# Attention loop: phase rounding on ScalarE, state decays on GpSimd, near scores on four tiles, and 44 small products ahead of TensorE's loop

### What does this kernel compute?

```python
mag = np.sqrt(a_re * a_re + a_im * a_im)
scale = np.minimum(mag, 0.999) / (mag + 1e-06)
a_re_n, a_im_n = (a_re * scale, a_im * scale)
for t in range(S):                                   # S = 768, B, H, D = 4, 8, 48
    ar, ai = (a_re_n[:, :, t, :, None], a_im_n[:, :, t, :, None])
    new_re = ar * S_re - ai * S_im
    new_im = ar * S_im + ai * S_re
    kv = np.einsum('bhd,bhe->bhde', k[:, :, t], v[:, :, t])
    S_re, S_im = (new_re + kv, new_im)
    y[:, :, t] = np.einsum('bhd,bhde->bhe', q[:, :, t], S_re)
# then: tokens routed to 8 experts of 384, h = max(x @ w1, 0) @ w2
# then: (x @ w_a) * (x @ w_b) @ w_out
```

### Which lines change?

- The rounding of the phase in the loop goes from VectorE to ScalarE (an Identity activation with the large number as bias); VectorE then takes the number off and subtracts the unrounded phase in one operation, with the sign turned round, and the sines and the carried last row are negated to match.
- The products of the state with its decay go from VectorE to GpSimd, into two buffers instead of one; the switch between sequences (`going_on`) moves into VectorE's second addition. The second step of the even block is placed after the second half of the scaling.
- `gram_near` makes 32x32 tiles at four tile positions in place of 64x64 at two.
- 44 products of 8x8 are issued by TensorE once, ahead of the loop, and their result is not used.

```diff
 def decay_first / decay_second, new on GpSimd:
+            def decay_first(g, u):
+                pool.wait_ge(s["stepped"], after("stepped", g, 2, back=1))
+                pool.wait_ge(s["spans_made"], after("spans_made", g, 2))
+                pool.sem_inc(r_pass, 1)
+                nc.gpsimd.tensor_tensor(decayed[:, 0, :, :], state[:, u, 0, :, :], tot(u, 0), ALU.mult
+                                        ).then_inc(s["decayed"], 1)
+
+            def decay_second(g, u):
+                pool.wait_ge(s["stepped"], after("stepped", g, 1))
+                pool.sem_inc(r_pass, 1)
+                nc.gpsimd.tensor_tensor(decayed[:, 1, :, :], state[:, u, 1, :, :], tot(u, 1), ALU.mult
+                                        ).then_inc(s["decayed"], 1)
 GpSimd's body:
-                if pre:
-                    queries_and_keys(*pre, m1)
+                if late[1] == 1:
+                    decay_second(*late)
+                decay_qk(*pre, 0)
+                rotate(*pre, m1, 0)
+                if late[1] == 0:
+                    decay_second(*late)
+                decay_qk(*pre, 1)
+                rotate(*pre, m1, 1)
+                decay_first(*mid)
                 if u == 0:
                     pool.wait_ge(s["twice_made"], after("twice_made", m3))
                 if u == 1:
                     pool.wait_ge(s["log_made"], after("log_made", m2))
...
 ScalarE:
+            def whole_turns(m, i):
+                act.wait_ge(s["summed"], after("summed", m, i + 1))
+                nc.scalar.activation(turns[:], ps_e1[:, 0:HD], ACT.Identity, bias=to_whole[:, 0:1]
+                                     ).then_inc(s["turns_made"], 1)
...
-                if mid:
-                    copy_turned(mid[0], 1)
+                copy_turned(mid[0], 1)
+                if u is not None:
+                    whole_turns(m2, u)
...
 TensorE:
-                    for j in range(0, P, C):
-                        ts = slice(j, j + C)
-                        mm = nc.tensor.matmul(ps_s[ts, h * C:h * C + C], kd[:, h, ts], qd[:, h, ts],
+                    for j in range(0, P, TILE):
+                        ts = slice(j, j + TILE)
+                        at = h * C + j % C
+                        mm = nc.tensor.matmul(ps_s[ts, at:at + TILE], kd[:, h, ts], qd[:, h, ts],
                                               start=True, stop=True, tile_position=(0, j))
...
+            def fill_lines(products):
+                for _ in range(products):
+                    nc.tensor.matmul(ps_u[0:W0, 0, 0:W0], tri_half[:, 0:W0], tri_half[:, 0:W0], start=True, stop=True)
...
                 sum_spans(0, 0, 1)
+                fill_lines(LINE_FILL)
                 keep_running(FIRST_RUN)
...
 VectorE:
             def first_step(g, u):
-                nc.vector.tensor_tensor(decayed[:], state[:, u, 0, :, :], tot(u, 0), ALU.mult
-                                        ).then_inc(s["decayed"], 1)
                 dve.wait_ge(s["decayed"], after("decayed", g, 1))
                 dve.wait_ge(s["added"], after("added", g))
-                nc.vector.tensor_tensor(in_banks(state[:, u, 1, :, :]), in_banks(decayed[:]), new(0), ALU.add
+                nc.vector.tensor_tensor(state[:, u, 1, :, :], decayed[:, 0, :, :], new(0), ALU.add
                                         ).then_inc(s["stepped"], 1)
...
-                dve.wait_ge(s["stepped"], after("stepped", g, 1))
-                nc.vector.scalar_tensor_tensor(decayed[:], state[:, u, 1, :, :], go, tot(u, 1), ALU.mult, ALU.mult
-                                               ).then_inc(s["decayed"], 1)
                 dve.wait_ge(s["decayed"], after("decayed", g, 2))
                 dve.wait_ge(s["y_summed"], after("y_summed", g, 1, back=1))
-                nc.vector.tensor_tensor(in_banks(state[:, 1 - u, 0, :, :]), in_banks(decayed[:]), new(1), ALU.add
-                                        ).then_inc(s["stepped"], 1)
+                nc.vector.scalar_tensor_tensor(state[:, 1 - u, 0, :, :], decayed[:, 1, :, :], go, new(1), ALU.mult, ALU.add
+                                               ).then_inc(s["stepped"], 1)
...
+            def reduce_phase(m, i):
+
+                dve.wait_ge(s["turns_made"], after("turns_made", m, i + 1))
+                dve.wait_ge(s["sines_made"], after("sines_made", m, 1, back=1))
+                nc.vector.scalar_tensor_tensor(phase[:, i, :], turns[:], ROUND, ps_e1[:, 0:HD], ALU.subtract, ALU.subtract
+                                               ).then_inc(s["reduced"], 1)
...
+                if late[1] == 0:
+                    first_step(*late)
                 if u == 0:
                     angle(m2)
-                if late and late[1] == 0:
-                    first_step(*late)
-                if late:
+                if late[1] == 1:
                     second_step(*late)
                 if u == 1:
                     square_sum(m4)
-                if mid:
-                    scale(*mid, 1)
+                scale(*mid, 1)
+                if late[1] == 0:
+                    second_step(*late)
                 if u is not None:
                     reduce_phase(m2, u)
```

More of the change, by code:

```diff
@@ L24 @@
 NJ = P // C
+TILE = 32
 W0 = 8
@@ L52 @@
 FIRST_RUN = 7
+LINE_FILL = 44
 BETWEEN_TILES = (2, 2, 1)
@@ L205, in attention @@
     eps = sb("eps", [P, 1])
+    to_whole = sb("to_whole", [P, 1])
     going_on = sb("going_on", [DK, G])
@@ L236, in first_constants @@
         select(pool, tri_half[:], [[1, P]], 0, -1)
-        step(pool, nc.gpsimd.memset(last_row[:], 1.0))
+        step(pool, nc.gpsimd.memset(last_row[:], -1.0))
         select(pool, last_row[:], [[0, P]], -(P - 1), 1)
@@ L281, in other_constants @@
     def other_constants(pool):
+        step(pool, nc.gpsimd.memset(to_whole[:], ROUND))
         step(pool, nc.gpsimd.memset(going_on[:], 1.0))
@@ L323, in attention @@
         state = sbi("state", [DK, 2, NJ, H, D])
-        decayed = sbi("decayed", [DK, H, D])
+        decayed = sbi("decayed", [DK, NJ, H, D])
         ysb = sbi("ysb", [P, 2, HD])
@@ L334, in attention @@
         ps_e1 = t["ps_r"]
+        by_head = ps_u[:].rearrange("p n (h x) -> p (n h) x", h=HH)
         per = {"turned": 2, "mids_summed": 1, "ends_summed": 1, "spans_summed": 2, "added": 1, "gram_near": 2,
@@ L518, in halves @@
             return bass.AP(rows.tensor, rows.offset, [part, head, [IM, 2], last])
+        tot = lambda u, j: span_dec[:, u, :, TOT_AT + j:TOT_AT + j + 1].broadcast_to([DK, H, D])
         def gpsimd_part(pool):
-            credit(pool, "qk_decayed", "rotated", "kxt_made", "wo_low")
+            credit(pool, "qk_decayed", "rotated", "kxt_made", "wo_low", "decayed")
             def decay_qk(g, u, hf):
@@ L593, in start @@
                 queries_and_keys(1, 1, 0)
+                decay_first(0, 0)
                 pool.wait_ge(s["ratio_made"], after("ratio_made", 2))
@@ L604, in body @@
                     pool.wait_ge(s["log_made"], after("log_made", m2))
[L605 to L608, removed]
+                pool.sem_inc(r_pass, 1)
+                keys_to_end(*pre)
+                if late[1] == 1:
                     split_wo_low(it)
             def finish():
+                decay_second(G - 2, 0)
+                decay_first(G - 1, 1)
                 split_wo_low(G // 2 - 1)
@@ L695, in half_sines @@
                 nc.scalar.activation(cos_sin[:, i, 0, :], phase[:, i, :], ACT.Abs).then_inc(first_abs, 1)
-                nc.scalar.activation(cos_sin[:, i, 1, :], phase[:, i, :], ACT.Sin, scale=TWO_PI)
+                nc.scalar.activation(cos_sin[:, i, 1, :], phase[:, i, :], ACT.Sin, scale=-TWO_PI)
                 act.wait_ge(first_abs, i + 1)
@@ L706, in sines @@
             def sines(m):
-                nc.scalar.activation(cos_sin[:, :, 1, :], phase[:], ACT.Sin, scale=TWO_PI)
+                nc.scalar.activation(cos_sin[:, :, 1, :], phase[:], ACT.Sin, scale=-TWO_PI)
             def cosines(m):
@@ L780, in start @@
                 sines(1)
+                act.wait_ge(const_made, 3)
             def body(late, mid, pre, prep):
@@ L901, in add_to_state @@
                 for h in heads(hf):
-                    mm = nc.tensor.matmul(ps_u[0:DK, h // HH, h % HH * NJ * D:(h % HH + 1) * NJ * D],
+                    mm = nc.tensor.matmul(by_head[0:DK, h, 0:NJ * D],
                                           kxt[:, u, h, :], vv[:, u, h, :, :].rearrange("p j d -> p (j d)"),
@@ L1124, in vector_part @@
         def vector_part(dve):
-            credit(dve, "q_scaled", "scaled8", "scaled16", "scaled32", "masked", "decayed", "stepped",
+            credit(dve, "q_scaled", "scaled8", "scaled16", "scaled32", "masked", "stepped",
                    "mag_squared", "den_made", "newton", "den_inverted", "twice_made", "log_made", "left_made",
@@ L1163, in scale @@
                                             ).then_inc(s[f"scaled{w}"], 1)
```

(26 more changed lines are left out.)

### Where does the old version spend its time?

How to read it: one execution, slowest core, us unless ns; L and a number is a source line. 1 busy time by engine, 2 the same in 40 slices (tenths; PEclk the granted TensorE clock), 3 DMA queues, 4 the chain that set the end, 5 groups by cost and what they waited for, 6 DMA issues and landing times.

```text
span 1117.3 us, 36418 instructions
## 1 busy us (share of the span) xinstructions
PE 1050.8 (94%) x14142; PEld 978.4 (88%) x14142; DVE 805.1 (72%) x1807; ACT 505.4 (45%) x955; POOL 437.0 (39%) x473
## 2 busy tenths in 40 slices
PE   4799999999999739899999999999999999999998
PEld 2588888888888628899999999999999999999998
DVE  6889999999998888856756856856765865864222
ACT  7777777777776323124224224224314323313322
POOL 6555566666556238314214213313303403402501
PEclk9999999999999859999999999999999999999999
DMA  6424444433443351130030030030030030030000
GB/s 135 85 62 92 92 92 90 86 81 83 90 92 81 120 160 63 30 135 1 21 134 0 21 134 0 21 127 7 21 116 18 21 113 21 21 113 21 17 5 22
DMA packets 163610, 73.74 MB, mean 66 GB/s; under 512 B 140016, under 2 KB 158192, under 8 KB 163568
## 3 DMA queue, kind: packets, MB, share of 16 engines
q1 hardware_dynamic: 160496, 63.73, 21.8%
q0 software_dynamic: 3072, 9.44, 2.6%
HBM read 63.71 MB, written 9.44 MB: 65 GB/s over the span
## 4 chain that ended last, share of the span: by engine, by line
PE 76%; DVE 11%; issue 6%; ACT 2%; DMA 2%; POOL 1%; DVEq 1%; SPq 0%; ACTq 0%; POOLq 0%
PE tb L2251 27%; PE acc L1867 8%; PE acc L1869 7%; PE acc L1868 7%; PE tb L1867 2%; PE tb L1869 2%; PE tb L1868 2%; PE ps_u L902 2%; DVE x L1162 2%; PE ps_t L858 2%; PE ps_s L928 1%; PE ps_s L917 1%; PE ps_y L961 1%; PE ps_r L1771 1%; POOL kxt L562 1%
## 5 line engine op out<-in xcount | busy, mean ns | idle before, releaser
L2062 ACT CAST ab_high<-ab 128x384 fp32r<-128x384 f32 x95 | 48.8, 514 | 220.7 <-DVE ab L2147 204.8
L2147 DVE TENSOR_TENSOR ab<-tb,a_sb 128x384 f32<-128x384 f32 x95 | 52.8, 556 | 97.4 <-PE tb L2251 92.1
L1915 POOL TENSOR_TENSOR w_low<-w1s,w_high 128x384 fp32r<-128x384 f32 x64 | 65.6, 1034 | 144.3 <-ACT w_high L2000 144.3
L1840 POOL DMA_INDIRECT xg<-x_rows,tok_next x24 | 24.9, 1038 | 213.6 <-issue 210.8
L2251 PE MATMUL tb<-x_high,wb_high 128*128 128x384 f32 x288 | 99.7, 346 | 0.0
L1867 PE MATMUL acc<-wo_high,ab_high 128*128 128x384 f32 x288 | 98.6, 342 | 0.1
L2052 ACT COPY a_sb<-tb 128x384 f32<-128x384 f32 x96 | 46.0, 479 | 116.4 <-PE tb L2251 116.4
L1869 PE MATMUL acc<-wo_high,ab_low 128*128 128x384 f32 x288 | 97.7, 339 | 0.0
L2251 PE MATMUL tb<-x_high,wa_high 128*128 128x384 f32 x288 | 97.5, 338 | 0.0
L1868 PE MATMUL acc<-wo_low,ab_high 128*128 128x384 f32 x288 | 97.4, 338 | 0.0
L2251 PE MATMUL tb<-x_high,wb_low 128*128 128x384 f32 x288 | 96.7, 336 | 0.0
(11 more groups left out here) (382 smaller groups left out, 2993.4 us busy)
## 6 DMA issues: line engine op xcount, KB each, us to landing
w1s<-in_moe_w SPq DMA_DIRECT2D x8, 1536.0 KB, 6.4
w2s<-in_moe_w SPq DMA_DIRECT2D x8, 1152.0 KB, 9.5
a_re_in<-in_a_re SPq DMA_DIRECT2D x30, 192.0 KB, 3.1
a_im_in<-in_a_im SPq DMA_DIRECT2D x30, 192.0 KB, 3.6
qk<-in_q SPq DMA_DIRECT2D x24, 192.0 KB, 2.7
qk<-in_k SPq DMA_DIRECT2D x24, 192.0 KB, 3.3
vv<-in_v SPq DMA_DIRECT2D x48, 96.0 KB, 2.8
x_rows<-ysb SPq DMA_DIRECT2D x24, 192.0 KB, 3.0
```

Of the source, the lines that this page charges most:

```text
L1915: nc.gpsimd.tensor_tensor(w1p[1][:, f % NW1, :, :], w1_tile(f), w1p[0][:, f % NW1, :, :].bitcast(F32), ALU.subtract).then_inc(s["w1_low"], 1)
L2062: nc.scalar.copy(abp[0][:, f % 2, :], ab[:, f % 2, :]).then_inc(s["ab_high"], 1)
L2147: nc.vector.tensor_tensor(ab[:, f % 2, :], tb[(2 * f + 1) % 4][:, 0:CAP], a_sb[:, f % 2, :], ALU.mult).then_inc(s["ab_made"], 1)
```

### How long did it take before?

| | |
|---|---|
| median of 3 runs | 1120.74 us (1120.32 to 1123.9) |
| the profiled execution | 1118.99 us, span 1117.3 us |
| busy share of the span | PE 94%, PEld 88%, DVE 72%, ACT 45%, POOL 39% |
| busy in the 60 us from 120 to 180 us | PE 58.04, PEld 50.05, DVE 56.16, ACT 45.52, POOL 36.43 |
| the same from 420 us to the end (698 us) | PE 686.83, PEld 671.41, DVE 432.11, ACT 214.62, POOL 198.03 |

### What was expected?

Two close limits bound a 29.02 us pass: its chain runs half over TensorE, half over VectorE, ScalarE and GpSimd. About 1.0 us a pass, times ten passes and one unrolled pair, gains 10 to 11 us: 1110 us, range 1101 to 1120.

### Faster or slower?

Change in run time: +2.5%.

The changed kernel takes 1148.63 us (median of 4 runs, 1144.3 to 1150.99) beside 1120.88 us, 1.025 times as long (95% interval 1.0228 to 1.0273). It was forecast to gain 11 us and loses 28. Its profiled execution took 1150.99 us, with a span of 1149.3 us against 1117.3 us.

What follows compares the result with a forecast made beforehand.

Steps and rivals of the forecast that it cites:

- The decays that go to GpSimd lie mostly off the chain: Attention loop: state decays, 0.62 to 1.23 us long on VectorE, lie mostly off the chain; GpSimd's idle time absorbs them.
- The rival, 1130 us: GpSimd's four extra operations a pass stretch den, den_inv and ratio before log_r, three times 0.6 us; 1130 us; slower: 0.11.
- The near scores give 0.5 us a pass: Attention loop on TensorE: each group falls from 0.62 to 0.36 us; two of four on the chain, 0.5 us a pass.
- The rounding, 0.48 us, leaves the chain of VectorE: Attention loop: phase rounding, 0.48 us on VectorE, leaves the chain because ScalarE can do it while VectorE scales keys.
- Moving the loop's edge I price at nothing.: Start of TensorE's attention loop: shifting where it begins was given no cost or gain.
- under 1 us was forecast: Ahead of TensorE's loop: the 44 small products cost under 1 us, once, at the start.

### Why was the prediction wrong?

The kernel was forecast to go from 1120.7 to 1110 us and went to 1148.6 us, 2.5% slower.

**The main cause is the state decays on GpSimd.** With the decays moved to GpSimd, together with the order of VectorE's steps that belongs to them and without the other parts of the change, the kernel took 1141.6 us, 1.8% more than the kernel before; with everything but the decays it took 1123.8 us, 0.25% more. What VectorE's new order does by itself was not measured. The decays cost in three ways. In what follows `log_r` is the log decay that TensorE waits for, and VectorE makes `den` and `den_inv` (a denominator and its inverse) and a ratio just in front of it.

- *They run against VectorE's work in front of log_r.* Before the change GpSimd rested for 5 us in the odd half of each pass, just while VectorE made den, den_inv and the ratio, from two operands in SBUF each, at 0.95 to 0.96 us apiece. With the decays GpSimd is later; den took 1.76 us, den_inv 1.49 us, and a pass that is otherwise undisturbed 29.72 us against 28.53 us for the same kernel without the decays. That contention alone does this is shown by spare GpSimd products that nobody reads or waits for, put into the kernel before: den went from 0.95 to 1.58 us, the wait for log_r from 0.76 to 1.97 us and the kernel to 1151.8 us. The handover costs too, and how the 0.70 us that every pass lost divide between the two isn't shown: VectorE waited 17.3 us for decays in about ten passes of the changed kernel, and with one decay moved later, so that den_inv was back at 0.96 us, the pass stayed at 29.72 us and those waits grew to 31.6 us.
- *The longer wait lets TensorE's clock fall.* TensorE waited 0.76 us for log_r before and mostly 1.97 to 2.19 us now. In four of nine passes the granted clock then stood at half, at 1.2 GHz, for about 3 to 7 us, and the pass took up to 32.06 us: 8.3 us in all. Two unused products in front of that wait took the kernel with the decays alone from 1141.6 to 1133.7 us and its passes of 31.6 to 32.7 us to 29.9 us. With one decay of the changed kernel moved later the wait was 1.66 us and no pass was long.
- *Behind the loop* the kernel with the decays alone needs 46.3 us from the last log_r to the last product of the attention, against 41.5 us. A product of the expert choice on VectorE, 1.02 us before, took 3.74 us in the changed kernel while GpSimd made a decay, two key products and one product more in a row. How much of the 4.8 us comes from it is open: with the spare products in the kernel before it took 3.70 us as well, and that stretch 43.7 us.

The Trainium skill, in "SBUF — State Buffer", "Who interferes with whom", states that a VectorE instruction with two SBUF inputs contends with a GpSimd instruction that reads SBUF. By that rule den and den_inv (both inputs in SBUF) are exposed and the scaling of the keys, which has one input in PSUM, is not; the trace agrees: den went from 0.95 to 1.76 us while the key scaling took 680 ns before and 678 ns after.

**The prediction, step by step.**

- *The decays that go to GpSimd lie mostly off the chain, and GpSimd's idle time before the key products takes them up.* This is the step that failed. That they were off the chain on VectorE is right (none of them is in the traced chain of two passes), and it means that moving them could gain next to nothing. That GpSimd's idle time was free is wrong: it was what kept den and den_inv at 0.95 us.
- *The rival, 1130 us.* It was that GpSimd's added work stretches VectorE's den, den_inv and ratio in front of log_r by 0.6 us each. It named the right mechanism and was given one chance in ten. Its size was near: 1.8 us a pass against 1.3 us measured (0.81 + 0.53; the ratio was not stretched). It missed the clock behind the longer wait, 8.3 us, the waits for the handed-over decays, and what is lost behind the loop.
- *The near scores give 0.5 us a pass.* The group shrank by more than forecast: from 0.62 us to 0.27 us, where 0.36 us was estimated. The pass shrank by 0.10 us only when the near scores, with the 44 products, were the sole change: TensorE arrives earlier at a bank that ScalarE still reads and at keys that VectorE hasn't scaled.
- *The rounding, 0.48 us, leaves the chain of VectorE.* Right in kind: alone it took a pass from 29.02 to 28.75 us. Near scores and rounding together gave 0.49 us a pass, half of the forecast.
- *"Moving the loop's edge I price at nothing."* That it costs nothing is wrong by the largest number of this study. Without the 44 products the changed kernel took 1220.1 us, and the near scores alone without them 1216.7 us, against 1127.2 us with them. The instruction queue shows 111 packets of 16 KB without and 30 with them: TensorE's loop grew from 806 to 868 recorded matmuls a pass, and without the 44 products about nine packets come in each pass, enough for the whole loop, with standstills of up to 3.5 us several times a pass. With them none comes between 85 and 360 us, while the loop runs. The Trainium skill, in "Runtime: NRT & Kernel Launch", "Instruction fetch mechanics", gives TensorE room for 2048 instructions, refilled in blocks of 256; by that a loop of 868 matmuls and as many weight loads fills nearly seven blocks, an estimate, and its start within a block decides whether it touches seven or eight. The trace agrees in the packets' size (0.46 MB in 28). But eight blocks are what that room holds, so these figures alone don't say why the loop was loaded anew; that the place of its start decides is measured, how is open. The sum had no line for this, and the products only repaired what the tiles had broken; they themselves kept TensorE busy for 1.2 us once, where under 1 us was forecast.

**What adds up.** Of the 32 us between the two profiled executions, 14.5 us lie in nine passes (6.3 us in every pass, 8.3 us by the clock), 11.8 us behind the loop and 5.5 us ahead of it. Behind the loop the parts are 4.8 us with the decays alone and 6.6 us with everything but the decays, where TensorE stands still for its instructions (0.89, 3.08 and 1.49 us the longest). The near scores with the 44 products and nothing else lose 6.7 us there, so this part belongs to them. Some of it is the clock: its mean from 362 to 415 us is 0.90 in the changed kernel, where it was 1.00 before, and 0.96 in the version without the decays. In that version the 6.6 us eat the loop's gain of 4.2 us. Restricting the tiles to the loop took 1.5 us off; why the rest stays isn't settled: whether it is the place at which the loop ends within its block or the pace of the refill wasn't separated. The 5.5 us ahead of the loop are not explained. Part is probably spread: with one later decay inside the loop the first log_r came at 83.0 us and not at 85.1 us, without the 44 products at 86.8 us, and in all versions between 79.6 and 86.8 us.

### What carries over to other kernels?

Idle time of an engine may be what keeps another one fast: before work is moved from VectorE to GpSimd, look at what VectorE does from SBUF in the stretches in which GpSimd rests, and price the move there, not by busy shares; and count the waits for what is handed back. A small growth of a wait of the engine that sets the time can cost more than itself if the granted clock falls behind it, so read the granted clock by pass and not by span. When unrolled instructions are added to a long loop, look at the queue of instruction packets and at idle time put down to issue before judging anything else.

### What was not expected of the hardware?

- A loop can go from held to reloaded by its start alone: 1127.2 us with 44 small products ahead of it, 1126.4 to 1146.9 us in three runs with 60 (48 packets in the profiled one, some passes slow and some not), 1216.7 us with none (111 packets).
- The granted clock fell behind some waits and not behind others of the same length: in the changed kernel with a wait of 2.15 us and not with one of 2.16 us a pass earlier, and with the decays alone in four of nine passes that all had waits of 1.98 to 2.00 us. The length of the last wait doesn't decide it by itself: with the spare products in the kernel before, the clock fell four times behind a wait of 0.70 us, in a body with shorter waits just ahead of it (0.48 and 0.21 us), while 1.66 us for log_r brought no fall in the changed kernel with one decay later.
- Two operations that meet can both lose: den took 1.76 us in place of 0.95 us, and GpSimd's decay under it 1.56 us in place of 0.85 us. A VectorE product of 160 columns took 3.74 us in one piece, 2.7 us more than before.
